# Early part of a fused convolution and two feed-forward layers: three TensorE products on constants ahead of the first convolution, its seventh tap on ScalarE, and other places for taps and weight splitting

## What was changed

Once the diagonal `square` stands, TensorE does three products of `square` with itself into PSUM, which the first real product overwrites. TensorE's part of the rest channels of tiles 0 and 1 has six taps in place of seven, three for each half of the rows; the seventh is a scaled copy on ScalarE straight into `conv[:, 1]`, and VectorE adds both PSUM halves to it (two additions), where ScalarE copied one half and VectorE added the other. ScalarE rounds the second quarter of layer 1's input weights, as it does the first. For tile 1, VectorE does one tap behind `g` of steps 2 and 3 and five behind `g` of steps 4 and 5, where it did three and three; the low parts of `g` 0 and 1 come behind the rest sum of tile 1. The four quarters of layer 2's weights are rounded and split at steps 8, 10, 12 and 17 in place of 7, 8, 10 and 12.

```diff
--- before.py
+++ after.py
@@ -159,7 +159,6 @@
         square_ready = sem("square_ready")
         taps_square_ready = sem("taps_square_ready")
         first_rest = sem("first_rest")
-        rest_copied = sem("rest_copied")
         rest_summed = sem("rest_summed")
         first_cross = sem("first_cross")
         x_turned = sem("x_turned")
@@ -191,7 +190,7 @@
         low, high = slice(0, REST), slice(REST, P)
 
         early_main, early_rest = py[:, 0], (py[:, 1], py[:, 3])
-        low_taps, high_taps = range((taps + 1) // 2), range((taps + 1) // 2, taps)
+        low_taps, high_taps = range(taps // 2), range(taps // 2, taps - 1)
         squares = mid.rearrange("p a (k c) -> p (a k) c", c=P)
         square, taps_square = squares[:, taps], squares[:, 0:taps]
         assert (taps + 1) * P == 2 * TILE
@@ -201,7 +200,7 @@
             return t * (taps - 1) if isinstance(t, int) and t < 2 else N_CONV * (t - 1)
 
         def copied_before(t):
-            return 3 * t if isinstance(t, int) and t < 2 else N_COPIED * t - 2
+            return N_COPIED * t
 
         def mid_low(t):
             if isinstance(t, int) and t == 0:
@@ -219,7 +218,7 @@
             return ((raw_in[:, q % 2], w_in[:, 0:4:2, cols], w_in[:, 1:4:2, cols]),
                     (raw_out[:, q % 2], w_out[:, blks, hi], w_out[:, blks, lo]))
 
-        second_steps = (steps - 1, steps, steps + 2, steps + 4)
+        second_steps = (steps, steps + 2, steps + 4, steps + 9)
 
         block = ctx.enter_context(nc.Block())
 
@@ -363,6 +362,8 @@
                     pool.wait_ge(first_hi, 2)
                     nc.gpsimd.tensor_tensor(wi[:, 3, cols], raw_in[:, b, 1], wi[:, 2, cols].bitcast(F32),
                                             ALU.subtract).then_inc(weights_ready[0], 1)
+                elif n == 1:
+                    pool.wait_ge(first_hi, 4)
                 else:
                     if n == 2:
                         pool.wait_ge(g_lo_ready, 2)
@@ -370,6 +371,7 @@
                     nc.gpsimd.tensor_copy(wi[:, 0:4:2, cols], raw_in[:, b]).then_inc(part_hi, 1)
                     copies += 1
                     pool.wait_ge(part_hi, copies)
+                if n:
                     nc.gpsimd.tensor_tensor(wi[:, 1:4:2, cols], raw_in[:, b], wi[:, 0:4:2, cols].bitcast(F32),
                                             ALU.subtract).then_inc(weights_ready[0], 1)
                 pool.wait_ge(raw_out_loaded[b], DMA * (n // 2 + 1))
@@ -396,7 +398,7 @@
 
                 if not (isinstance(n, int) and n < 2):
                     pe.wait_ge(g_ready, n - 1)
-                if first_use:
+                if first_use and j % q_steps == 0:
                     pe.wait_ge(weights_ready[layer], W_PARTS * (j // q_steps) + 1)
                 if split is not None:
                     pe.wait_ge(split, 2 * tile + 2)
@@ -424,10 +426,10 @@
 
             def conv_rest(t):
 
-                pe.wait_ge(x_copied, (2, 4)[t])
+                pe.wait_ge(x_copied, (2, N_COPIED + 1)[t])
                 pe.wait_ge(x_turned, (2, 3)[t])
                 if t:
-                    pe.wait_ge(rest_summed, t)
+                    pe.wait_ge(rest_summed, 2 * t)
                 for k in low_taps:
                     mm_0 = nc.tensor.matmul(early_rest[0], taps_square[low, k, :], x_turn[low, 1, k:k + TILE],
                                             start=k == 0, stop=k == low_taps[-1])
@@ -497,7 +499,7 @@
                 for i, (c_0, c_1) in enumerate(((0, 1), (2, 3), (1, 0), (3, 2))):
                     opens = j == 0 and i < 2
                     if isinstance(n, int) and n == 0 and i == 0:
-                        pe.wait_ge(rest_summed, 2)
+                        pe.wait_ge(rest_summed, 4)
                     if before is not None and i < 2:
                         pe.wait_ge(out_summed, 2 * before - 1 + i)
                     elif isinstance(n, int) and n == 0 and i < 2:
@@ -563,8 +565,11 @@
                 mm = nc.tensor.matmul(py[:, 0, part * taps:(part + 1) * taps], head_of[:, part, :],
                                       taps_soft[:], start=True, stop=True)
             mm.then_inc(taps_spread, 1)
-
-            pe.wait_ge(taps_ready, 1)
+            pe.wait_ge(square_ready, 5)
+            for _ in range(3):
+                nc.tensor.matmul(early_rest[0], square, square.unsqueeze(1).to_broadcast([P, TILE // P, P]),
+                                 start=True, stop=True)
+
             pe.wait_ge(taps_square_ready, 1)
             conv_rest(0)
             first_of_hidden()
@@ -626,7 +631,7 @@
                 copy(x_turn[:, part, 0:halo], tails[:, part, bass.ds(slot * halo, halo)], x_copied)
 
             def first_tap(t, part):
-                nc.scalar.activation(early_main if isinstance(t, int) and t == 0 else conv[:, part],
+                nc.scalar.activation(early_main if isinstance(t, int) and t == 0 and not part else conv[:, part],
                                      x_turn[:, part, halo:halo + TILE], ACT.Copy,
                                      scale=taps_of[:, part, halo:taps]).then_inc(x_copied, 1)
 
@@ -640,12 +645,16 @@
                 sc.wait_ge(x_turned, 1)
                 first_tap(0, 0)
                 sc.wait_ge(x_turned, 2)
+                first_tap(0, 1)
                 save_tails(0)
 
             def copy_second_rest():
                 sc.wait_ge(tail_saved, 1)
                 sc.wait_ge(first_rest, 2)
                 copy_halo(1, 1)
+                sc.wait_ge(in_split, 2)
+                sc.wait_ge(x_turned, 3)
+                first_tap(1, 1)
 
             def copy_second_main():
                 sc.wait_ge(in_split, 1)
@@ -666,12 +675,6 @@
                 first_tap(t, 1)
                 save_tails(t)
 
-            def copy_early_rest(t):
-                sc.wait_ge(first_rest, 2 * t + 2)
-                if t:
-                    sc.wait_ge(in_split, 2 * t)
-                copy(conv[:, 1], early_rest[0], rest_copied)
-
             def round_in_main(t):
                 if isinstance(t, int) and t == 0:
                     sc.wait_ge(conv_step, taps - 1)
@@ -682,7 +685,7 @@
 
             def round_in_rest(t):
                 if early(t):
-                    sc.wait_ge(rest_summed, t + 1)
+                    sc.wait_ge(rest_summed, 2 * t + 2)
                 copy(a_twin[0][:], conv[:, 1], in_rounded)
 
             def round_in(t):
@@ -710,10 +713,10 @@
             def copy_res(t):
                 copy_low(step_2(t) + steps, res_low)
 
-            def first_weights():
-                sc.wait_ge(raw_in_loaded[0], 3 * DMA)
+            def first_weights(q):
+                sc.wait_ge(raw_in_loaded[q], 3 * DMA)
                 for part in range(2):
-                    copy(win[0][:, 2 * part, 0:q_cols], raw_in[:, 0, part], first_hi)
+                    copy(win[0][:, 2 * part, q * q_cols:(q + 1) * q_cols], raw_in[:, q, part], first_hi)
 
             def round_second_weights(q):
                 for (raw, hi, lo), loaded, part in zip(second_weights(q), (raw_in_loaded, raw_out_loaded), (3, 1)):
@@ -757,16 +760,15 @@
             sc.wait_ge(tails_clear, 1)
             sc.wait_ge(taps_ready, 1)
             copy_first_x()
-            first_weights()
+            first_weights(0)
             round_in_main(0)
-            copy_early_rest(0)
             round_in_rest(0)
+            first_weights(1)
             copy_second_rest()
             for j in range(2):
                 nonlinear(0, j, j)
-            round_g(0, 0, 0)
-            copy_early_rest(1)
-            round_g(0, 1, 1)
+            for j in range(2):
+                round_g(0, j, j)
             for two in range(2, steps, 2):
                 if two == 6:
                     sc.wait_ge(h_ready, 2 * steps)
@@ -777,7 +779,6 @@
                     copy_second_main()
                 for j in (two, two + 1):
                     round_g(0, j, j)
-            round_second_weights(0)
             round_of(1, step_1(1))
             with sc.Fori(2, last) as t:
                 round_of(t, step_1(t))
@@ -843,7 +844,7 @@
                     early = isinstance(t, int) and t < 2
                     part, tap = (0, i) if early else (i % 2, i // 2)
                     if tap == 0:
-                        ve.wait_ge(x_copied, copied_before(t) + (4 if part else 3 if early else 2))
+                        ve.wait_ge(x_copied, copied_before(t) + (4 if part else (3, 4)[t] if early else 2))
                     else:
                         ve.wait_ge(conv_step, conv_before(t) + (i if early else i - 1))
                     so_far = early_main if isinstance(t, int) and t == 0 else conv[:, part]
@@ -852,8 +853,12 @@
                         in1=so_far, op0=ALU.mult, op1=ALU.add).then_inc(conv_step, 1)
 
             def sum_early_rest(t):
-                ve.wait_ge(rest_copied, t + 1)
-                nc.vector.tensor_tensor(conv[:, 1], early_rest[1], conv[:, 1], ALU.add).then_inc(rest_summed, 1)
```

(13 more changed lines are left out.)

## What the kernel has to compute

```python
def _attn_ref(x, weight):                       # x (4, 4096, 192), weight (8, 7)
    ...
    w = np.exp(weight - np.max(weight, axis=-1, keepdims=True))
    w = w / (np.sum(w, axis=-1, keepdims=True) + 1e-09)
    x_pad = np.concatenate([np.zeros((B, pad, D), dtype=np.float32), x], axis=1)
    ...
    out = np.einsum('hk,bskhg->bshg', w, x_unf)
    return out.reshape(B, S, D)

def _moe_ref(x, w_in, w_out):                   # (16384, 192) @ (192, 2048) @ (2048, 192)
    h = x @ w_in
    g = h - np.tanh(h)
    return g @ w_out

def _moe2_ref(x, w_in, w_out):
    h = np.maximum(x @ w_in, 0.0)
    return h * h @ w_out
```

## The kernel as it stood

| | us |
|---|---|
| median of 3 runs | 2273.14 (2273.05 to 2273.95) |
| profiled execution, its own time | 2273.42 |
| its span in the trace | 2271.6 |
| TensorE matmul busy | 2257.2 (99%) |
| TensorE weight load busy | 2162.4 (95%) |
| VectorE busy | 1690.3 (74%) |
| ScalarE busy | 1220.2 (54%) |
| GpSimd busy | 31.1 (1%) |
| granted TensorE clock, mean | 1.0 |

### Its profile

One profiled execution on the slowest core, in us unless ns is written; L12 is line 12 of the kernel. 1 busy time (PEld: TensorE's weight loads), 2 busy tenths in 40 slices (PEclk: granted clock), 3 DMA queues, 4 the chain that ended last, 5 costly groups with the idle time before them and its releaser, 6 DMA issues.

```text
span 2271.6 us, 60959 instructions
## 1 busy us (share of the span) xinstructions
PE 2257.2 (99%) x25632; PEld 2162.4 (95%) x25632; DVE 1690.3 (74%) x1796; ACT 1220.2 (54%) x1454; POOL 31.1 (1%) x31
## 2 busy tenths in 40 slices
PE   8999999999999999999999999999999999999999
PEld 6899999999999999999999999999999999999999
DVE  7877777777777777777777777777777777777755
ACT  5555555555555555555555555555555555555544
POOL 5000000000000000000000000000000000000000
PEclk9999999999999999999999999999999999999999
DMA  5301011111111010110101101011111111010010
GB/s 128 73 18 33 16 32 32 24 24 21 28 32 31 17 32 16 32 32 16 32 16 32 32 17 31 16 32 32 25 23 22 27 32 32 16 32 19 21 25 15
DMA packets 310847, 66.56 MB, mean 29 GB/s; under 512 B 271904, under 2 KB 308768, under 8 KB 310816
## 3 DMA queue, kind: packets, MB, share of 16 engines
q1 hardware_dynamic: 310816, 66.10, 13.9%
HBM read 40.89 MB, written 25.17 MB: 29 GB/s over the span
## 4 chain that ended last, share of the span: by engine, by line
PE 97%; DVE 2%; ACT 0%; issue 0%; SPq 0%; DMA 0%; DVEq 0%; ACTq 0%
PE py L528 23%; PE ph L405 20%; PE py L522 20%; PE ph L418 16%; PE ph L407 6%; PE py L520 5%; PE ph L420 5%; PE py L530 2%; DVE g L801 1%; DVE g_lo L810 0%; PE py L517 0%; PE py L525 0%; DVE conv L850 0%; PE py L432 0%; ACT act L606 0%
## 5 line engine op out<-in xcount | busy, mean ns | idle before, releaser
L522 PE MATMUL py<-wout,g_hi 64*128 64x384 f32 x4096 | 1180.2, 354 | 0.0
L528 PE MATMUL py<-wout,g_hi 64*128 64x384 f32 x3968 | 1154.0, 355 | 0.0
L530 PE MATMUL py<-wout,g_lo 64*128 64x192 f32 x4096 | 1010.9, 247 | 0.0
L520 PE MATMUL py<-wout,g_lo 64*128 64x192 f32 x3968 | 983.4, 248 | 0.0
L606 ACT ACTIVATE act<-ph 128x1024 f32<-128x1024 f32 x512 | 520.4, 1017 | 679.9 <-PE ph L420 671.7
L530 PEld LDWEIGHTS py<-wout,g_lo 64*128 64x128 f32 x4096 | 766.6, 187 | 4.6
L522 PEld LDWEIGHTS py<-wout,g_hi 64*128 64x128 f32 x4096 | 753.6, 184 | 4.4
L520 PEld LDWEIGHTS py<-wout,g_lo 64*128 64x128 f32 x3968 | 743.5, 187 | 0.7 <-DVE g_lo L810 0.2
L528 PEld LDWEIGHTS py<-wout,g_hi 64*128 64x128 f32 x3968 | 731.4, 184 | 0.0
L810 DVE TENSOR_TENSOR g_lo<-g,g_hi 128x1024 fp32r<-128x1024 f32 x512 | 625.9, 1223 | 121.5 <-ACT g_hi L600 118.0
L803 DVE SCALAR_TENSOR_TENSOR g<-ph,act 128x1024 f32<-128x1024 f32 x256 | 312.7, 1221 | 217.2 <-ACT act L606 217.2
(11 more groups left out here) (108 smaller groups left out, 3551.1 us busy)
## 6 DMA issues: line engine op xcount, KB each, us to landing
x_squares<-in_x SPq DMA_DIRECT2D x256, 64.0 KB, 2.2
raw_in<-mid_dram SPq DMA_DIRECT2D x248, 64.0 KB, 2.3
mid_dram<-mid SPq DMA_DIRECT2D x32, 384.0 KB, 2.6
out_y<-raw_out SPq DMA_DIRECT2D x31, 384.0 KB, 2.7
raw_out<-in_moe_w_out SPq DMA_DIRECT2D x8, 384.0 KB, 4.6
raw_in<-in_moe_w_in SPq DMA_DIRECT2D x8, 256.0 KB, 3.7
raw_in<-in_moe_w_in SPq DMA_DIRECT2D x16, 128.0 KB, 3.8
conv<-mid_dram SPq DMA_DIRECT2D x8, 64.0 KB, 2.3
```

Of the source, the lines that this page charges most:

```text
L520: nc.tensor.matmul(py[:, c_1, 0:channels], g_lo[high, s, toks_1], w[high, f, 0:channels], start=False, stop=False)
L522: nc.tensor.matmul(py[:, c_0, 0:2 * channels], g_hi[low, s, toks_0], w[low, f, :], start=start, stop=False)
L528: mm_1 = nc.tensor.matmul(py[:, c_1, 0:2 * channels], g_hi[high, s, toks_1], w[high, f, :], start=False, stop=stop)
L530: mm_0 = nc.tensor.matmul(py[:, c_0, 0:channels], g_lo[low, s, toks_0], w[low, f, 0:channels], start=False, stop=stop)
```

## Measured

About level: a run takes 0.21% more time than it did.

| | before | after |
|---|---|---|
| median of 11 runs, us | 2273.31 (2272.98 to 2273.95) | 2277.88 (2277.34 to 2280.01) |
| ratio to before, 95% interval | | 1.0021 (1.0012 to 1.0030) |
| span of the profiled execution, us | 2271.6 | 2275.7 |

The change makes the kernel 4.57 us slower. The profiled execution shows 4.1 of them in its span.

A forecast was written before the change was run, and what follows sets the result against it. Behind about 100 us TensorE never idles, so only the start and VectorE's late PSUM handouts count: 1.3 + 0.8 + 2.0 = 4.1 us gained, less 0.8, is 3.3 us, so 2269.8 us, range 2267.3 to 2272.8.

The forecast's parts named there:

- 4.1 us gained: Before about 100 us: 1.3 us from the start, 0.8 from the second tile's tap, 2.0 from VectorE's waits.
- 0.8 us given back: Late move of the first result, behind a later-released weight load, plus the fourth quarter in layer 2's steps: 0.8 us lost.
- The fourth quarter in layer 2's steps: Layer 2's steps: the fourth weight quarter lands there, a cost counted within the 0.8 us taken off.
- The way to a slower kernel that I named: Late move holds up VectorE, fourth quarter the PSUM sums, 3 us each: 2275.0 us; slower by over 0.2% had chance 0.03.
- The earlier start: First convolution: products end near 12.9 us, then VectorE's two additions limit; first hidden steps come 1.3 us earlier.
- TensorE's saved tap of the second tile: Second tile's products on TensorE: one tap fewer saves some 0.8 us.
- VectorE's waits: Weight loads wait 5.6 us for g; two taps moved behind g and a quarter moved out free about 2 us.

The follow-up runs named there:

- the move first: Changed kernel with the move of tile 0's first result issued ahead of the load of layer 2's last weight quarter: 2272.64 us, ratio 0.9996.
- all quarters back: Changed kernel with the four quarters of layer 2's weights back at steps 7, 8, 10 and 12: 2272.80 us, ratio 0.9998.
- the early part: The change without its moved quarters; the run without it is the kernel before with only the quarters at steps 8, 10, 12 and 17: 2278.61 us, ratio 1.0024.

## Looking back

### Why the prediction was wrong

**The main cause.** Layer 2's second quarter of weights was split two steps later, at step 10 in place of 8. On the sync engine the load of the last quarter waits for that split, and the move of tile 0's first result was queued behind that load. So the move was issued at 67.92 us in place of 63.79, with its data ready at 62.3; VectorE waited 3.35 us for it, TensorE 4.65 us, and TensorE then ran at 1.2 GHz for much of the next stretch. With only the order of the two transfers exchanged in the changed kernel it took 2272.64 us in place of 2277.88; with only the quarters moved in the kernel before it took 2278.61 us. One edit takes the loss away, the other makes it.

**The sign was wrong, and one term did it.** I forecast 2269.8 us, made of 4.1 us gained and 0.8 us given back; the kernel took 2277.88 us. The step that failed is the 0.8 us. I saw the mechanism (the move stands behind a load released two steps later) and mis-sized it. From `g` of step 12 to `g` of step 16 the kernel before took 20.05 us, the changed kernel 24.85 us, and the changed kernel with the two transfers exchanged 20.04 us: the late move cost 4.80 us, where I had put less than 0.8. A part of it could have been worked out from the trace before. A quarter costs the queue until its split, then 2.1 us to issue the load; the store and the loads back take 3.03 + 4.04 + 2.3 us; and the transposes had only some 3.8 us of slack (issues done at 70.86, landed near 73.2, wanted at 76.99). A move issued 4.1 us later against work that itself comes 1.4 us earlier is 5.5 us late against those 3.8: 1.7 us of waiting, an estimate.

**Two things made it larger than such a sum.** The store took 4.80 us to land behind a weight load that had just been issued, and 4.71 us in the kernel with only the quarters moved. In the kernel before it took 3.03 us, and in the five other variants, all without a load just ahead of it, 2.62 to 3.19 us. These 1.8 us more and the 1.7 us together are 3.5 us, near the 3.35 us that VectorE waited. That the load's packets were in its way is what these numbers suggest; it wasn't tried by itself. And the wait was long enough for the clock to fall: 4.68 us for work of 3.14 us, 1.54 us more. The waits of 1.2 us at the same place in the kernel before and with the move first left the granted clock at 1.00. My forecast priced a wait at its length only.

**The fourth quarter in layer 2's steps was rightly named as a cost there, but moved alone it pays.** The stretch from `g` of step 16 to `g` of step 18 took 9.50 us in place of 8.75, 0.75 us more, and the same 0.75 us with the move first. I had put 0.8 us for it and the late move together; the two cost 4.80 + 0.75 = 5.55 us. What I left out is what the quarter frees at step 12. With only the fourth quarter at its new step and the other three at their old ones, the kernel took 2272.11 us; with all four at their old steps it took 2272.80 us.

**The way to a slower kernel that I named** had the late move and the fourth quarter lose 3 us each, 6 us in all, for 2275.0 us. Its two reasons were the right ones. Its sizes were not: 4.80 and 0.75 us, with 1.54 us of the first from the clock, which it did not name. That 5.55 us comes near 6 is luck, and 2275.0 us was too low because it kept 4.1 us of gain. I had given slower by over 0.2% only 3%.

**The gain was 1.43 us and not 4.1 us.** That was the lead at `g` of step 12, where the loss began, and a part of it can be the difference between two traces in when the same early code gets going. The forecast had three terms.

- The earlier start: 1.3 us forecast. The first tanh came 0.64 us earlier, but with only the quarters moved, which leaves the start as it was, it came 0.82 us earlier, so no gain at the start is shown. TensorE's part went even better than forecast: the first convolution's products ended near 12.0 us, where 12.9 was forecast and the copy of their sum started at 14.98 before. The step that failed is the one behind it. The rounded rest was subtracted in 2.07 us, next to a subtraction on GpSimd from 14.85 to 16.68 us, where the same operation took 0.85 us before. With the products left out and the move first it took 1.06 us, and the kernel took 2272.42 us against 2272.64 with them. In all seven traces of the changed kernel and its variants the operation ended 0.54 or 0.55 us behind GpSimd's, however early its input came. In the trace before, GpSimd's ended at 16.30 us and VectorE's at 17.85, so by this no more than 17.85 - 16.85 = 1.0 us could be gained there, an estimate.
- TensorE's saved tap of the second tile: 0.8 us forecast, and it was there. Six passes ran where eight had, and from the tanh of step 0 to that of step 2 it took 6.31 us in place of 7.16. But the lead of 1.49 us at the tanh of step 2 was down to 0.73 us at `g` of step 6, because by then VectorE's last tap set the time.
- VectorE's waits: 2.0 us forecast, from the taps moved behind `g` and the quarter moved out. The lead of 4.86 us at `g` of step 4 is real and was lost by step 6. ScalarE had the tanh of step 6 queued behind the rounding of the convolution's last tap, and waited 7.78 us for that tap, which is the last of the five now put together:

```profile
46.14 0.63 ACT L605 ACTIVATE a_hi<-conv 128x512 fp32r<-128x512 f32 x1 [7.78 <-DVE conv L851]
...
47.20 1.92 ACT L611 ACTIVATE act<-ph 128x1024 f32<-128x1024 f32 x2
```

With the taps back at three and three (and the move first) the kernel took 2272.03 us, against 2272.64 with one and five. The ranges of the two overlap. Only the quarter that left the stretch ahead of step 8 gave something: from `g` of step 6 to `g` of step 12 the changed kernel took 24.10 us, and 25.25 us with all quarters back. Without the early part it gave less, 24.57 us in place of 24.80.

**What is left of the gain.** With the loss undone by the order of the transfers, the change is worth 0.7 us (2272.64 us against 2273.37 for the kernel before, measured beside it), and the 95% interval of the ratio, 0.9987 to 1.0005, holds no change.

### What to carry to other kernels

When work moves later, follow the semaphores that it raises into the DMA queue: a transfer waits for all that stands ahead of it, so a load released two steps late holds back a store whose data have long been there. Compute the slack of such a transfer (landing against first use) in the trace before, and price a wait that outgrows it by more than its length, since TensorE may come back at half its clock. A lead on one engine counts only if the next engine's queue doesn't hold an older item that waits for the same deferred work. And before a lead of less than 1 us in one trace is put down to a change, look at the same code in a second trace.

### What the runs showed of the hardware

- TensorE's granted clock was 1.00 in the stretches around waits of about 1.2 us and 0.54 in the one behind a wait of 4.65 us. With a wait of 4.25 us that ended at 83.18 us it was 0.70 from 80 to 82 us, while TensorE still stood, and 0.50 from 82 to 86 us. Products that take 3.14 us at 2.4 GHz took 4.68 and 5.14 us. At the kernel's start the column doesn't show the pace: it reads 1.00 from 4 to 16 us in the kernel before, although products of 512 columns started 0.85 us apart from 10.19 us on and 0.43 us apart from 19.60 us on.
- VectorE's subtraction of two SBUF operands, 64x512, took 0.69 us alone, 1.06 and 1.95 to 2.07 us beside a GpSimd subtraction, by how much of it was still to come; the 128x512 tap took 0.75 us in the mean of the whole run and 2.33 us when it started at 32.10 us, beside GpSimd's subtraction of 31.17 to 33.87 us. The Trainium skill, SBUF — State Buffer, section SBUF: two separate sides, says that such a VectorE operation and a GpSimd operation that reads SBUF lock each other out for a whole instruction. The trace agrees: 2.07 us from 15.15 us end 0.54 us behind the end of GpSimd's subtraction at 16.68 us, and 0.54 or 0.55 us behind it in six further traces.
